# Attention gates of two batches in halves, the affine part behind the square, and the carry's combination on VectorE

### What does this kernel compute?

```python
def _attn_ref(q, k, v, a_re, a_im):
    mag = np.sqrt(a_re * a_re + a_im * a_im)
    scale = np.minimum(mag, 0.999) / (mag + 1e-06)
    a_re_n, a_im_n = (a_re * scale, a_im * scale)
    ...
    for t in range(S):
        ar, ai = (a_re_n[:, :, t, :, None], a_im_n[:, :, t, :, None])
        new_re = ar * S_re - ai * S_im
        new_im = ar * S_im + ai * S_re
        kv = np.einsum('bhd,bhe->bhde', k[:, :, t], v[:, :, t])
        S_re, S_im = (new_re + kv, new_im)
        y[:, :, t] = np.einsum('bhd,bhde->bhe', q[:, :, t], S_re)
```

### What was edited?

The gates of batches 2 and 3, made in the loop's first two steps, go through ScalarE and VectorE in two halves of the 48 steps (the sum of squares and the inverse root with its Newton step; the squares ahead of them, and scaling and the products behind them, stay whole). For batches 1, 2 and 3 ScalarE does the affine part (t0) after the square and not before it, with a count of its own on the semaphore, and VectorE waits for it only before the second step of the root. The combination of the carry with the prefixes moves from GpSimd to VectorE for batches 1 and 2; VectorE did it for 0 and 3 already.

```diff
+        def root_level(b, half):
+            return b - 1 if half == 0 and b > 0 else b
+
+        def level(b, half):
+            return b if half == 0 and not (isinstance(b, int) and b == 0) else b + 1
...
-        CARRY_IN = ("vector", "gpsimd", "gpsimd", "vector")
+        CARRY_IN = ("vector", "vector", "vector", "vector")
...
             def rsqrt(b, par, half=None):                      # ScalarE
 
                 u0, u1, u2 = gate_parts(par, half)
-                act.wait_ge(done(sum_ready, half), b + 1)
+                act.wait_ge(done(sum_ready, half), level(b, half))
                 chain.link(nc.scalar.activation(u1, u0, ACT.Ln))
                 chain.link(nc.scalar.activation(u1, u1, ACT.Exp, scale=-0.5, bias=consts["log_max"][:, 0:1]))
-                if half is None:
-                    nc.scalar.activation(t0, u1, ACT.Identity, scale=-EPS / MAG_MAX, bias=consts["unity"][:, 0:1])
                 nc.scalar.activation(u2, u1, ACT.Square, scale=1.0 / MAG_MAX).then_inc(done(rsqrt_ready, half), 1)
+                if not (isinstance(b, int) and b == 0):
+                    nc.scalar.activation(t0[:, span(half), :], u1, ACT.Identity, scale=-EPS / MAG_MAX,
+                                         bias=consts["unity"][:, 0:1]).then_inc(done(rsqrt_ready, half), 1)
 
             def minus(b, par, half=None):
                 u0, u1, u2 = gate_parts(par, half)
-                act.wait_ge(done(unit_ready, half), b + 1)
+                act.wait_ge(done(unit_ready, half), level(b, half))
...
                 if scan_follows:
-                    rsqrt(i + 2, par)
+                    for half in range(2):
+                        rsqrt(i + 2, par, half)
...
             def magnitude(b, par, half=None):                  # VectorE
                 u0, u1, u2 = gate_parts(par, half)
-                dve.wait_ge(done(squares_ready, half), b + 1)
+                dve.wait_ge(done(squares_ready, half if isinstance(b, int) and b == 0 else None), b + 1)
...
             def rsqrt(b, par, half=None):
 
                 u0, u1, u2 = gate_parts(par, half)
-                dve.wait_ge(done(rsqrt_ready, half), b + 1)
+                dve.wait_ge(done(rsqrt_ready, half), max(1, 2 * root_level(b, half)))
                 chain.link(V.scalar_tensor_tensor(u2, u2, -0.5, u0, ALU.mult, ALU.mult))
+                if not (isinstance(b, int) and b == 0):
+                    dve.wait_ge(done(rsqrt_ready, half), 2 * root_level(b, half) + 1)
                 chain.link(V.scalar_tensor_tensor(u1, u2, 1.5, u1, ALU.add, ALU.mult))
...
                 if scan_follows:
-                    magnitude(i + 2, par)
+                    for half in range(2):
+                        magnitude(i + 2, par, half)
                 mask(i, 0)
                 mask(i, 1)
...
                 if scan_follows:
-                    rsqrt(i + 2, par)
+                    for half in range(2):
+                        rsqrt(i + 2, par, half)
```

### What did one profiled run look like?

One profiled execution on the slowest core, in us unless ns is written; L12 is line 12 of the kernel. 1 busy time (PEld: TensorE's weight loads), 2 busy tenths in 40 slices (PEclk: granted clock), 3 DMA queues, 4 the chain that ended last, 5 costly groups with the idle time before them and its releaser, 6 DMA issues.

```text
span 864.2 us, 11792 instructions
## 1 busy us (share of the span) xinstructions
PE 666.2 (77%) x4094; PEld 597.8 (69%) x4095; DVE 699.7 (81%) x997; ACT 558.9 (65%) x863; POOL 313.1 (36%) x313
## 2 busy tenths in 40 slices
PE   0027258765874696698899999999989999999991
PEld 0027258655763686597699888888878888888881
DVE  4989996899699979746678888888679888788872
ACT  5160657355725533656788878987877897898770
POOL 0000003200440000000566657656645765765662
PEclk9999976857887698899799999999999999999997
DMA  8330410423014200392101010100110010001003
GB/s 273 111 145 1 164 55 10 138 58 125 11 28 85 99 20 19 73 343 46 36 0 35 4 38 1 38 36 1 39 37 0 2 35 36 0 1 38 1 1 115
DMA packets 50549, 49.63 MB, mean 57 GB/s; under 512 B 29744, under 2 KB 45104, under 8 KB 47920
## 3 DMA queue, kind: packets, MB, share of 16 engines
q1 hardware_dynamic: 38704, 43.48, 15.1%
q10 hardware_dynamic: 10144, 5.32, 2.5%
q0 software_dynamic: 1632, 0.01, 0.1%
HBM read 37.77 MB, written 15.79 MB: 62 GB/s over the span
## 4 chain that ended last, share of the span: by engine, by line
PE 28%; DVE 14%; issue 5%; ACT 3%; POOL 2%; DVEq 0%; POOLq 0%; ACTq 0%
PE pH L1810 5%; PE pH L1812 5%; PE pH L1811 5%; PE pA L1826 5%; PE pA L1828 4%; PE pA L1827 4%; DVE num L1682 3%; DVE pR L1689 2%; DVE g L1686 2%; DVE g L1695 2%; ACT pR L1605 2%; DVE g L1692 1%; POOL quad L1539 1%; DVE onehot_upto L1730 1%; DVE onehot L1727 1%
## 5 line engine op out<-in xcount | busy, mean ns | idle before, releaser
L1539 POOL TENSOR_TENSOR quad<-quad,hsq 128x512 f32<-128x512 f32 x96 | 126.5, 1318 | 89.6 <-ACT hsq L1586 89.4
L1531 POOL TENSOR_TENSOR g_lo<-g,g_hi 128x512 fp32r<-128x512 f32 x96 | 124.5, 1297 | 67.3 <-ACT g_hi L1611 67.3
L1826 PE MATMUL pA<-w_out_hi,g_hi 128*128 128x394 f32 x384 | 133.0, 346 | 7.0 <-DVE rows L1702 4.6
L1682 DVE SCALAR_TENSOR_TENSOR num<-g,coef,pR 128x512 f32<-128x512 f32 x96 | 71.8, 748 | 78.3 <-ACT pR L1605 70.6
L1828 PE MATMUL pA<-w_out_hi,g_lo 128*128 128x394 f32 x384 | 131.6, 343 | 0.0
L1827 PE MATMUL pA<-w_out_lo,g_hi 128*128 128x394 f32 x384 | 131.5, 342 | 0.0
L1810 PE MATMUL pH<-xT_hi,w_in_hi 128*128 128x512 f32 x285 | 116.4, 408 | 9.1 <-DVE g L1692 7.1
L1812 PE MATMUL pH<-xT_hi,w_in_lo 128*128 128x512 f32 x285 | 114.4, 401 | 0.0
L1811 PE MATMUL pH<-xT_lo,w_in_hi 128*128 128x512 f32 x285 | 114.1, 400 | 0.0
L1585 ACT ACTIVATE quad<-pH,coef 128x512 f32<-128x512 f32 x96 | 65.4, 681 | 31.2 <-PE pH L1812 27.8
L1826 PEld LDWEIGHTS pA<-w_out_hi,g_hi 128*128 128x128 f32 x384 | 72.4, 189 | 13.4 <-DVE rows L1702 6.3
(11 more groups left out here) (207 smaller groups left out, 1471.1 us busy)
## 6 DMA issues: line engine op xcount, KB each, us to landing
qin<-in_q_dram SPq DMA_DIRECT2D x4, 1152.0 KB, 8.5
vt<-in_v_dram SPq DMA_DIRECT2D x24, 192.0 KB, 3.7
kin<-in_k_dram SPq DMA_DIRECT2D x4, 1152.0 KB, 5.1
xT<-x_cols SPq DMA_DIRECT2D x6, 768.0 KB, 4.4
out_dram<-rows SPq DMA_DIRECT2D x6, 768.0 KB, 3.7
x_cols<-xout ACTq DMA_DIRECT2D x46, 96.0 KB, 2.1
are<-in_a_re_dram SPq DMA_DIRECT2D x3, 1152.0 KB, 5.2
aim<-in_a_im_dram SPq DMA_DIRECT2D x3, 1152.0 KB, 7.6
```

The costliest lines, as they stand in the source:

```text
L1531: nc.gpsimd.tensor_tensor(g_lo[:, f % RG, :], g[:, f % RG, :], g_hi[:, f % RG, :].bitcast(f32), ALU.subtract).then_inc(g_split, 1)
L1539: nc.gpsimd.tensor_tensor(quad[:, t, :], quad[:, t, :], hsq[:, t, :], ALU.add).then_inc(quad_ready, 1)
L1682: scaled = mark(V.scalar_tensor_tensor(top_, g[:, e % RG, :], coef[:, 0:1], r, ALU.add, ALU.mult))
L1826: T.matmul(pA[t][:, 0:W], g_hi[:, f % RG, ts], w_out_hi[:, f, :], start=(f == 0), stop=False)
```

### What were the times without the change?

| | before |
|---|---|
| median of 3 runs | 869.72 us (869.48 to 871.94) |
| profiled execution | 866.03 us |
| its span | 864.2 us |
| VectorE (DVE) busy | 699.7 us, 81% |
| TensorE (PE) busy | 666.2 us, 77% |
| ScalarE (ACT) busy | 558.9 us, 65% |
| GpSimd (POOL) busy | 313.1 us, 36% |
| mean granted TensorE clock | 0.92 |

### Did it help?

Faster: a run takes 1.4% less time than it did.

| | before | changed |
|---|---|---|
| timed beside each other, median | 869.6 us (4 runs, 868.24 to 871.94) | 857.69 us (4 runs, 853.07 to 858.94) |
| ratio, 95% interval | | 0.9857 (0.9814 to 0.99) |
| profiled execution | 866.03 us | 858.04 us |
| its span | 864.2 us | 856.3 us |

The kernel became 1.4% faster, 11.9 us by the medians. The two profiled executions differ by only 8.0 us; the experiments show why.

A forecast was written before the change was run, and what follows sets the result against it. VectorE was taken to bound the kernel around the change; 3.6 us (first step), 3.0 (next step) and 2.1 (batch 1) sum to 8.7 us, less a few tenths for extra waits: 861.4 us, 8 in 10 between 859.0 and 864.8.

The forecast's parts named there:

- The sum ended where the attention ends: Whole kernel: 3.6 + 3.0 + 2.1 = 8.7 us, all from the attention, less a few tenths for extra waits, giving 861.4 us.
- VectorE bounds the attention and a microsecond saved there arrives: Between 120 and 330 us VectorE waits little and bounds the kernel; a microsecond saved there was expected to reach the end.
- Batch 1, affine part behind the square, 2.1 us: Batch 1, gates still whole: VectorE waited 2.39 us for the square at 62.70 and could start 2.1 us earlier.
- Gates of batches 2 and 3 in halves, 3.1 us each: Batch 2's root would end near 146.6 instead of 149.7, with ScalarE's half passes about 1.15 us; batch 3 gains the same.
- The carry's combination, about 0.5 us and then about zero: First step: application 3.6 us earlier, gates included. Second: 2.1 us work added on VectorE, 1.9 us back from two gate products.
- The total of the attention, 8.7 us: Sum of 3.6 us for the first step, 3.0 for the next and 2.1 for batch 1.
- The rival, that TensorE at a lower clock takes the gain back: TensorE becomes the limit or gets a lower clock, all is given back, ScalarE's copies come later: 872 us; slower 0.02.

### Why the prediction missed the size

The kernel before took 869.6 us and the changed one 857.69 us (ratio 0.9857, 0.9814 to 0.99). The main cause is the one forecast, and it is about 7 us of it: in the attention VectorE waited for ScalarE and GpSimd, and these waits ahead of and in the first two steps were cut. A second cause of some 4 us was not in the forecast: the changed VectorE program no longer idles 4.3 us in the dense layer, and three waits added to the old program, which do no work, take that idle time away as well. The forecast of 861.4 us had the direction right, and its range (859.0 to 864.8) ended too high.

- **The sum ended where the attention ends: the step that failed.** It put the rest of the program at no gain. That rest took 453.9 to 455.7 us in five profiles before and 450.5 and 451.4 us in two after. Most of it lies in one group of the dense layer: from one store of its rows to the next it took 74.7 to 75.7 us in five profiles before and 71.6 and 72.0 us in two after. VectorE idled there 4.2 to 4.5 us in every profile of the old program, with nothing named that it waited for. With three waits that were already met added on VectorE, and no other change, that idle time vanished, three instruction packets in place of six moved around it, the same group took 72.5 us, and the kernel went from 869.05 to 865.82 us. The interval of that ratio (0.994 to 1.0006) touches 1. With the carry's move alone, which saves 0.65 us by itself, the idle time was gone as well and the kernel took 864.26 us beside 867.49 (0.995 to 0.9994). Both ratios lie within the 0.4% by which the old kernel differed from itself in another measurement, so it is the traces that carry this step. That the idle time is VectorE's instruction loading is inferred from the packets and the missing releaser. It lies where the loop over the dense layer's groups begins its second turn. The Trainium skill, "Runtime: NRT & Kernel Launch", section "Instruction fetch mechanics", says that a taken branch to a target outside the loaded window stalls until it is fetched. The place of the idle time fits that, but the longer program takes the same branch without the idle time, and no run shows why. The last 0.8 us of the group go beside a shorter idle time of ScalarE at the same place (1.07 instead of 1.78 us); its cause was not tested.
- **VectorE bounds the attention and a microsecond saved there arrives: right for the changed kernel, but not in every variant.** The third step's first mask started at 299.9 and 299.1 us in two profiles of the changed kernel and at 306.8 to 307.6 us in five of the one before. Against an execution of the kernel before that met the same clock in that step (0.81, span 867.2 us), the lead was 7.1 us at that mask and 6.8 us at the end of the attention. With the affine part moved alone the mask came 5.5 us earlier than in the first profile before, but the attention ended at 413.1 us, no earlier than in the three long executions of the old kernel (412.6 to 413.2 us).
- **Batch 1, affine part behind the square, 2.1 us: right.** VectorE's wait fell from 2.39 to 0.27 us.
- **Gates of batches 2 and 3 in halves, 3.1 us each: over-sized.** From the start of the sum of squares on VectorE to the end of the root it took 16.5 and 16.4 us before and 13.6 and 14.2 us after, a gain of 2.9 and 2.2 us. The sum had each half pass of ScalarE at 1.15 us; the exponential and the affine part took 1.24 to 1.26 us. In the second step ScalarE's logarithm also started 2.98 us behind the sum of squares instead of 2.58, after waits for TensorE's key tiles. Within these two steps the order earns more than the halves: with the affine part and the carry moved and the gates whole, the root ended after 14.3 and 14.7 us, so the order gave 2.1 and 1.7 us and halving 0.7 and 0.5.
- **The carry's combination, about 0.5 us and then about zero: right.** The sum wrote a net 3.0 us for the second step, where its own terms give 3.1 - 2.1 + 1.9 = 2.9. Moved alone, the combination gave 0.6 us in the first step and 0.05 in the second, where the two gate products fell from 3.44 and 3.55 to 2.56 and 2.55 us and paid for the 2.06 us of new work. These products read two SBUF operands while GpSimd worked; the Trainium skill, "GPSIMD Engine Reference", section "Specifications", says that GpSimd's SBUF interfaces are shared with VectorE and contend with its instructions that have two SBUF inputs. The trace agrees by these 0.9 and 1.0 us.
- **The total of the attention, 8.7 us: a little too large.** The terms measured 2.1, 3.5 and 2.3 us, 7.9 together; the lead of the changed kernel's two profiles at the third step's first mask was 6.9 and 7.7 us against the first profile before, as the executions' starts differ by up to 0.9 us.
- **The rival, that TensorE at a lower clock takes the gain back: it did not come for the changed kernel, but it did in a near variant.** From the third step's first mask to the carry's combination TensorE had its full clock (2.4 GHz) in the first profile before and 0.81 of it as a mean in the changed kernel, so parts at 1.2 GHz, and the stretch took 18.4 instead of 14.95 us. But three of five profiles of the old kernel show the same 18.1 to 18.4 us at the same 0.81. The first profile, 866.03 us, was shorter than the 869.6 us of the timed median by luck, and that is nearly all of why the profiled executions differ by 8.0 us and the medians by 11.9. With the affine part moved alone, one profile shows 24.2 us at a mean clock of 0.58 and the whole lead gone; with the carry moved as well and the gates whole, one shows 22.6 us at 0.62.

What stays open is how much of each part's lead becomes time. By the medians, beside 867.49 us, the affine part alone gave 2.8 us and the carry alone 3.2 us, neither clearly more than the 3.2 us that the three added waits gave; the two together gave 8.0 us. The traces do not explain why the two give more together than apart. Halving took the median from 859.47 to 858.34 and 857.69 us; whether it also helps to avoid the long low-clock stretch was not separated from chance.

### What carries over to other kernels?

Before splitting work to overlap two engines, look at the order of the producer's passes: a pass that the consumer needs only one instruction later goes behind the one it waits for. That alone gave 3.8 of some 5 us that order and halves together gave in two steps here. Then follow the lead to the end of the program, because a lead of 5.5 us in the middle of the attention was gone at its end in one variant. Check the profile before against the timed median; if it is a short execution, take another profile before reading a difference of 3 us as an effect. An idle time whose releaser is "issue" can belong to the place of the code: add a few harmless instructions to see whether it goes, and do not credit an edit with it.

### What did the runs show of the hardware?

Three added VectorE waits that do nothing took away an idle time of 4.3 us some 400 us later in the program; the other four longer VectorE programs lacked it too. One unchanged kernel's executions spread from 862.6 to 875.25 us, and in its profiles the same step of the attention took 14.4 to 18.4 us, by where TensorE's stretches at 1.2 GHz fell. Beside GpSimd's elementwise work, two products of 128x2304 float32 numbers took 3.44 and 3.55 us instead of 2.55.
